# Both groups of the odd tile's normed transposes ahead of the next tile's first up half

## The diff under test

In every round from the third on, TensorE issues the second group of four normed transposes of tile `p1` ahead of the nine matmuls of `up(t0, 0)` and no longer behind them. The other engines' streams are as they were. In the last round there is no `up`, and in the first two there is no `p1`, so eleven rounds are touched.

```diff
                 if last_one:
                     norm_transposed(p1, 0)
-                if here:
-                    up(t0, 0)
                 if last_one:
                     norm_transposed(p1, 1)
+                if here:
+                    up(t0, 0)
                 if now:
                     levels(g, 2)
```

More of the change, by code:

```diff
@@ L1386, in _ @@
                     norm_transposed(p1, 0)
+                if last_one:
+                    norm_transposed(p1, 1)
                 if here:
                     up(t0, 0)
-                if last_one:
-                    norm_transposed(p1, 1)
                 if now:
```

## What the kernel has to compute

```python
# attention, per batch and head, for t in range(768)
y[t] = r[t] @ (state + (u * k[t]) v[t]^T)
state = w[t][:, None] * state + k[t] v[t]^T

# dense layer on x = y as [3072, 384], w_in [384, 1024], w_out [1024, 384]
h = x @ w_in
e = np.exp(h - h_max)
solu = h * e / (sum(e) + 1e-09)
ln = (solu - mu) / np.sqrt(var + 1e-06) * g_ln
x = ln @ w_out

# experts on x [3072, 384], w_gate [384, 8], w1 [8, 384, 1024], w2 [8, 1024, 384]
expert_idx = np.argmax(x @ w_gate, axis=1)
out[mask] = gate_w[mask, None] * (np.maximum(x[mask] @ w1[e], 0) @ w2[e])
```

## The kernel as it stood

| | us |
|---|---|
| median of 3 runs | 769.47 |
| lowest and highest | 769.4, 771.88 |
| profiled execution, its own time | 767.29 |
| profiled execution, its span | 765.7 |

### Its profile

How to read it: one execution, slowest core, us unless ns; L and a number is a source line. 1 busy time by engine, 2 the same in 40 slices (tenths; PEclk the granted TensorE clock), 3 DMA queues, 4 the chain that set the end, 5 groups by cost and what they waited for, 6 DMA issues and landing times.

```text
span 765.7 us, 25137 instructions
## 1 busy us (share of the span) xinstructions
PE 720.9 (94%) x10104; PEld 632.8 (83%) x10105; DVE 471.5 (62%) x886; ACT 300.8 (39%) x571; POOL 294.4 (38%) x364
## 2 busy tenths in 40 slices
PE   7889999999999999999998879999999999999993
PEld 3587898888888888888877768999999999999993
DVE  6977888988888898888775582384365253400000
ACT  4243334333424343343434423444444444444441
POOL 4410033212132141423323123566566565655552
PEclk9899999999999999999999999999999999999997
DMA  9530215133134413343000644546333433111100
GB/s 337 190 148 2 107 45 167 30 140 126 44 133 140 146 51 121 126 130 122 24 3 34 180 132 141 170 133 205 106 130 120 124 118 121 41 38 42 37 21 10
DMA packets 31513, 81.04 MB, mean 106 GB/s; under 512 B 3770, under 2 KB 15077, under 8 KB 29888
## 3 DMA queue, kind: packets, MB, share of 16 engines
q1 hardware_dynamic: 25472, 63.73, 24.8%
q0 software_dynamic: 5376, 15.20, 6.1%
q10 hardware_dynamic: 576, 0.79, 0.3%
HBM read 68.08 MB, written 13.01 MB: 106 GB/s over the span
## 4 chain that ended last, share of the span: by engine, by line
PE 52%; issue 20%; POOL 16%; DVE 4%; ACT 2%; POOLq 2%; DMA 1%; ACTq 1%; DVEq 0%
PE PM L1245 14%; PE PH L1212 13%; POOL LNT L456 9%; PE PL L1124 8%; POOL out_rows L441 3%; PE PL L1156 3%; POOL RKW L433 2%; PE PL L1349 2%; PE PL L1140 2%; PE PM L1198 2%; PE PL L1184 2%; PE PM L1232 1%; PE PL L1232 1%; PE PH L1326 1%; POOL XT L448 1%
## 5 line engine op out<-in xcount | busy, mean ns | idle before, releaser
L1326 PE MATMUL PH<-WB,XT 128*128 (+1 forms) x558 | 139.5, 403 | 2.1 <-POOL XT L448 1.3
L1349 PE MATMUL PL<-WB,LNT 128*128 (+1 forms) x744 | 138.7, 342 | 2.4 <-POOL LNT L456 2.4
L1349 PEld LDWEIGHTS PL<-WB,LNT 128*128 128x128 f32 x744 | 129.7, 190 | 2.7 <-issue 2.6
L1326 PEld LDWEIGHTS PH<-WB,XT 128*128 128x128 f32 x558 | 103.5, 190 | 25.5 <-issue 2.4
L1212 PE MATMUL PH<-WB,XT 128*128 128x512 f32 x432 | 113.1, 406 | 1.3 <-DVE XT L597 1.0
L1245 PE MATMUL PM<-WB,LNT 128*128 128x394 f32 x576 | 112.1, 347 | 1.1 <-DVE LNT L627 1.1
L698 DVE CAST WB<-RAW 128x512 fp32r<-128x512 f32 x84 | 45.7, 558 | 103.8 <-PE PH L1326 61.9
L456 POOL TENSOR_TENSOR LNT<-HE,LNT 128x512 fp32r<-128x512 f32 x60 | 81.3, 1373 | 66.4 <-ACT HE L1072 66.4
L1245 PEld LDWEIGHTS PM<-WB,LNT 128*128 128x128 f32 x576 | 103.1, 188 | 3.1 <-issue 1.3
L1124 PEld LDWEIGHTS PL<-RKW 48*64 48x64 f32 x4608 | 76.2, 137 | 27.4 <-issue 21.7
L1212 PEld LDWEIGHTS PH<-WB,XT 128*128 128x128 f32 x432 | 79.1, 190 | 18.0 <-DVE XT L597 1.2
(11 more groups left out here) (173 smaller groups left out, 963.4 us busy)
## 6 DMA issues: line engine op xcount, KB each, us to landing
RAW<-in_w SPq DMA_DIRECT2D x32, 768.0 KB, 4.6
RKW<-in_rkw SPq DMA_DIRECT2D x12, 1024.0 KB, 5.5
RAW<-in_rk_rows SPq DMA_DIRECT2D x12, 768.0 KB, 5.4
RKW<-in_rkw SPq DMA_DIRECT2D x12, 512.0 KB, 6.4
RKW<-xs POOLq DMA_DIRECT2D x29, 193.0 KB, 2.7
V<-in_v SPq DMA_DIRECT2D x12, 384.0 KB, 7.0
RKW<-in_w_in SPq DMA_DIRECT2D x1, 1536.0 KB, 9.4
RAW<-in_w_out SPq DMA_DIRECT2D x1, 1536.0 KB, 16.1
```

The source lines that it names most:

```text
L1326: last = nc.tensor.matmul(PH[:, 512 * half:512 * half + 512], x_of[x][:, k * P:(k + 1) * P], WB[:, at(off, w * WSZ + k * F + 512 * half, 5 ...
L1349: last = nc.tensor.matmul(PL[:, F + 512 * par:F + 512 * par + DM], HRT[x][:, k * P:(k + 1) * P], WB[:, at(off, (2 + w) * WSZ + k * DM, DM) ...
```

## Expected

The prediction took TensorE to bound the kernel where the change acts. It took 5.8 us of wait off 769.5 us and added back 1.5 us, giving 765.2 us, range 763.0 to 768.9.

## Timing with the edit

Run time went down by 0.8%.

The changed kernel takes 762.20 us (median of 14 runs, 759.78 to 764.42). The kernel before, run beside it, took 768.96 us (median of 14 runs, 763.36 to 773.58). The ratio is 0.992 with a 95% interval of 0.9899 to 0.9941, that is 6.2 us less of 769.5 us, between 4.5 and 7.8 us. The profiled execution took 760.81 us and its span is 759.2 us.

What follows compares the result with a forecast made beforehand.

Steps and rivals of the forecast that it cites:

- TensorE bounds the stage: Where the change acts, TensorE is 94% busy over the span; VectorE and ScalarE mostly wait for it.
- The wait goes entirely: TensorE's wait before the odd tile's x transposes (L1198) for VectorE's low half goes: 5.8 us in 11 times.
- About 1.5 us stays or comes back: Of the 5.8 us at L1198, about 1.5 us stays or returns as TensorE waits for VectorE in busier rounds.
- The time of the wait, taken from the matmul row: In the round read, L1198 starts at 255.52 after 0.43 us idle; TensorE was ready at about 255.09.
- The way to slower: VectorE's queue still delays the second subtraction; eight transposes cost 0.3 us at the up half in 11 rounds: 772.8 us; chance 0.07.
- The way to no gain: TensorE arrives early at a later level and gives all back, ending at 769 us; chance 0.25 for within 0.3%.
- No new wait ahead of the moved transposes: The moved transposes wait for the split that the up half waited for anyway, so no new wait appears there.

## Afterwards

### Why the prediction was right in its mechanism and fell short in its size

The prediction had three parts: TensorE bounds the stage and its idle time there is what can be won; the wait of the x transposes for the low half of the second group of normed transposes goes entirely, 5.8 us in 11 rounds; about 1.5 us of it stays or comes back in busier rounds, so that 4.3 us are gained and 765.2 us are left, in a range from 763.0 to 768.9 us.

- **TensorE bounds the stage: right.** In a full round it was busy for 32.10 of 32.80 us before and 32.06 of 32.08 us after. VectorE was busy for 28.57 us in both. The windows over that round, of before and then of after (bounds and length, busy time and instructions of TensorE's matmuls, its weight loads, VectorE, ScalarE and GpSimd, then the granted clock, the DMA share and GB/s):

```profile
249.83:282.63 32.80, 32.10 (x694) 28.34 (x694) 28.57 (x57) 13.43 (x26) 7.87 (x11) 1.00 0.28 99
```

```profile
247.33:279.41 32.08, 32.06 (x694) 28.24 (x694) 28.57 (x57) 13.42 (x26) 8.59 (x11) 1.00 0.28 102
```

- **The wait goes entirely: right, and it is the main cause of the outcome.** TensorE's wait for VectorE's low half, ahead of the odd tile's x transposes, was 0.43 us in each of ten rounds and 1.49 us in the last, and it is 0 after. Over the ten full rounds TensorE's busy time hardly moved, 319.20 and 318.94 us for the same 6803 matmuls; its idle time fell from 9.98 to 4.51 us, 1.7 us of which are pauses of another kind. Where the second up half was put ahead of the waiting transposes in the kernel before, and no normed transpose moved, the wait went as well and the ratio was 0.9922, as that of the change. Where the waiting transposes were put ahead of level 2 in the changed kernel, the wait was 6.2 us again and the kernel took 1.0053 of the time before. With the second group of normed transposes only one matmul earlier than in the kernel before, the wait was 3.2 us and the ratio 0.9953. So eight transposes in a row are neither needed for the gain nor enough for it.
- **About 1.5 us stays or comes back: wrong, and this is the step that failed.** What came back was one wait, in one round: the transposes that now stand in front wait for the split of x 1.15 us where the up half had waited 0.95 us (1.60 us in a second trace). So 0.2 to 0.65 us were given back, and 5.2 to 5.6 us kept, where 4.3 us had been forecast. The prediction had reckoned with busier rounds in which TensorE would wait for VectorE all the same. There was one, near 380 us, and it had that wait already before the change: the wait that went was the same 0.43 us in all ten full rounds, and VectorE, busy for 28.57 us of a round of 32, was idle again for 0.47 us right after its second subtraction. In the kernel whose second up half alone was moved, the wait for the split of x was 1.49 us, so its size isn't owed to the moved transposes alone. That could have been suspected ahead of the change: 5.8 us less the longest wait, 1.5 us, is 0.43 us for each of the other ten, just what the round that was read had shown.
- **The time of the wait, taken from the matmul row: right within 0.1 us a round.** From the first normed transpose to the x transposes the round got shorter by 0.49 us (4.83 to 4.34 us); the matmul row had shown 0.43 us of idle time there, and the weight loads 0.51 us. The whole round fell by 0.72 us, from 32.80 to 32.08 us, which is the wait of 0.43 us and a pause of 0.28 us that the first has and the second hasn't. The Trainium skill, Perfetto Trace Analysis, section "Tensor Engine Instruction (MATMUL, LD_WEIGHTS)", says that the end of a TensorE instruction in a profile is an estimate and not a measurement; the two figures of this one wait, 0.43 and 0.51 us, agree with that. Over ten rounds the matmul rows give 4.1 us (ten times 0.43 us less the 0.2 us given back) and the weight loads 4.9 us; the rounds fell by 4.0 us without their pauses.
- **The way to slower, a gap at the up half behind eight transposes: didn't come.** The up half starts at 249.19 us, before the modelled end of the transposes, with no idle time. Nor did VectorE's queue hold the second subtraction: it ended 0.34 us before TensorE needed it, where about 0.3 us had been forecast.
- **The way to no gain, an early TensorE that waits at a later level and gives all back: didn't come.** Apart from the wait for the split of x, no wait of TensorE for another engine in the ten rounds grew.
- **No new wait ahead of the moved transposes, as they wait for the split of x that the up half waited for anyway: right.** It is the same wait with another owner, 0.95 us before and 1.15 us after.

The measured ratio of 0.992 stands for 6.2 us, with 4.5 to 7.8 us in its interval; the 5.2 to 5.6 us that the rows account for lie inside it, and the forecast 4.3 us just outside. By stretches it is the same: ten rounds without their pauses fell from 325.2 to 321.2 us, and from the start of the last round to its last normed transposes it went from 24.5 to 22.8 us, 5.7 us together.

The term that was mis-sized doesn't explain the whole miss. With 0.2 to 0.65 us in place of 1.5 us the sum gives 763.9 to 764.3 us, and 762.2 us were measured. Of what is left, 0.5 us is that the kernel before took 768.96 us beside it and not 769.47 us; the last 1.2 to 1.6 us stand in no row. They are no more than the interval allows, and runs of equal granted clock come nearer to the rows: five runs of each kernel at 0.983 have medians of 766.4 us before and 761.4 us changed, 5.0 us apart, and eight of each at 0.981 have 767.7 and 761.9 us, 5.8 us apart. The clock isn't what gained the time: in the ten rounds it was 1.00 before and after. The trace of after is 6.5 us shorter than that of before, but about 1.7 us of it are pauses without a semaphore in the ten rounds, 4.0 us before and 2.3 us after; a second trace of the changed kernel had 4.0 us. They say nothing of the change. What makes these pauses wasn't tried and stays open.

The Trainium skill, Perfetto Trace Analysis, section "Optimization Strategy", reads the same gap repeated on the engine that should be saturated as a sign that there may not be enough SBUF or PSUM for the next tile. The trace agrees: the gap of 0.43 us in ten rounds is a wait for one PSUM bank, which the second group of transposes fills and the next x transposes need. What removed it here was no further bank but an order in which other work fills the time.

### What to carry to other kernels

On the engine that bounds a stage, an equal wait in every round was here worth its length times its count, 5.8 us, of which 0.2 to 0.65 us came back; the engine that it waited for had idle time of its own in the round. The cover can be put on either side: issue the producer earlier, or put independent work between it and the wait; both gave 0.992. Before taking anything off for busier rounds, see in the trace whether the wait is uneven from round to round, and leave a margin between the time that the releaser ends and the time that the engine arrives: here it was 0.34 us, and arriving 1.1 us earlier undid the gain.

### What the runs showed of the hardware that was not expected

TensorE's stream paused where the profile names no semaphore, mostly in front of or within groups of small matmuls of 32 or 48 columns: 5.2 us in the trace of before, 4.0 and 5.7 us in two traces of the changed kernel, single pauses of 0.2 to 1.4 us. Several stand at the same place in all three traces, ahead of the last 31, 15 and 13 matmuls of a group of L1156, so they go with the place in the instruction stream, though their length varies; why wasn't tried. Two traces of one kernel, 759.2 and 763.9 us, differ by nearly as much as the wait that was studied, most of it before the rounds, at a granted clock of 0.97 and 0.85 from 60 to 80 us. Over whole runs the time goes with the mean granted clock as well: the kernel before took 759.5 us at 0.995 and 773.5 us at 0.974. So such a change is judged by many runs and by rounds of equal clock, and not by two spans. Breaking an accumulation of nine matmuls after the eighth, for four transposes into another bank, cost nothing that can be seen: TensorE was busy for 318.93 us in the ten rounds of that kernel and for 319.20 us in those of the kernel before.
